# Moving the operands of the matmuls to different byte offsets modulo 512

### What does this kernel compute?

```python
scores = scale * x @ state.T;   a = softmax(scores);    xread = a @ state      # B,H = 8,8; S,Ns,D = 512,32,64
scores2 = scale * state @ x.T;  a2 = softmax(scores2);  sread = a2 @ x
x = concat([xread, sread], axis=2)        # as 8 * 544 rows of 512 values, float32
h = maximum(x @ w_in, 0.0)                # 512 -> 2048
x = h * h @ w_out                         # 2048 -> 512
a = x @ w1; b = x @ w2                    # 512 -> 1024, twice
out = (a * b @ w3) @ w_out2               # 1024 -> 1024 -> 512
```

### What was edited?

Two strips of 64 bytes, which nothing reads or writes, are put into SBUF: one before the aT tiles, one before the v tiles. The `line` strip behind them becomes 128 bytes shorter, so all that follows stays in place. The tiles laid by hand are moved to match. Start addresses modulo 512:

| tiles | before | after |
|---|---|---|
| X_hi, X_lo, GA, GB, top, a2T, x_hi, x_lo | 128 | 128 |
| aT_hi, aT_lo, s_odd | 128 | 192 |
| v_hi, v_lo (512 columns), bd_hi, bd_lo | 128 | 256 |
| v_hi, v_lo (256 columns), st_r, bd_r | 448 | 448 |
| E_s, G_s | 320 | 384 |
| x_tok_hi | 448 | 64 |

```diff
-    AT_AT = 86656
-    BD_AT = 139904
+    AT_AT = 86720
+    BD_AT = 140032
     SHIFT = 320
+    STEP = 64
-    ST_AT = 135808
-    V_AT = 111232
+    ST_AT = 135936
+    V_AT = 111360
...
+        gap_a = sb("gap_a", [P, STEP // 4])
         aT_hi = sb("aT_hi", [P, 2, HG, S], F32R)
         aT_lo = sb("aT_lo", [P, 2, HG, S], F32R)
         t1 = sb("t1", [P, 2, C])
         t2 = sb("t2", [P, 2, C])
+        gap_v = sb("gap_v", [P, STEP // 4])
         v_hi = sb("v_hi", [P, 4, C], F32R)
         v_lo = sb("v_lo", [P, 4, C], F32R)
...
-        spare = sb("line", [P, 48])
+        spare = sb("line", [P, 48 - 2 * STEP // 4])
...
-        E_s = [nc.alloc_sbuf_tensor_at(f"E_s{i}", [P, 2 * KM, C], F32R, offset=E_AT + i * 2 * KM * C * 4 - SHIFT)
+        E_s = [nc.alloc_sbuf_tensor_at(f"E_s{i}", [P, 2 * KM, C], F32R, offset=E_AT + i * 2 * KM * C * 4 - SHIFT + STEP)
                for i in range(2)]
-        G_s = nc.alloc_sbuf_tensor_at("G_s", [P, Q * HG, 2, C], F32R, offset=GA_AT - SHIFT)
-
-        x_tok_hi = nc.alloc_sbuf_tensor_at("x_tok_hi", [P, R, S], F32R, offset=E_AT + SHIFT - 512)
-        st_r = nc.alloc_sbuf_tensor_at("st_r", [P, KM, NT], F32R, offset=ST_AT + SHIFT)
-        bd_r = nc.alloc_sbuf_tensor_at("bd_r", [P, KM, NT], F32R, offset=BD_AT + SHIFT)
+        G_s = nc.alloc_sbuf_tensor_at("G_s", [P, Q * HG, 2, C], F32R, offset=GA_AT - SHIFT + STEP)
+
+        x_tok_hi = nc.alloc_sbuf_tensor_at("x_tok_hi", [P, R, S], F32R, offset=E_AT - STEP)
+        st_r = nc.alloc_sbuf_tensor_at("st_r", [P, KM, NT], F32R, offset=ST_AT + SHIFT - 2 * STEP)
+        bd_r = nc.alloc_sbuf_tensor_at("bd_r", [P, KM, NT], F32R, offset=BD_AT + SHIFT - 2 * STEP)
...
-            at = 0 if n == C else SHIFT // 4
+            at = 0 if n == C else (SHIFT - 2 * STEP) // 4
```

### What did one profiled run look like?

One profiled execution on the slowest core, in us unless ns is written; L12 is line 12 of the kernel. 1 busy time (PEld: TensorE's weight loads), 2 busy tenths in 40 slices (PEclk: granted clock), 3 DMA queues, 4 the chain that ended last, 5 costly groups with the idle time before them and its releaser, 6 DMA issues.

```text
span 1184.6 us, 15983 instructions
## 1 busy us (share of the span) xinstructions
PE 1180.8 (100%) x5737; PEld 997.3 (84%) x5737; DVE 808.5 (68%) x1242; ACT 556.3 (47%) x984; POOL 103.5 (9%) x147
## 2 busy tenths in 40 slices
PE   9999999999999999999999999999999999999999
PEld 7888888888888888888888988888888888888888
DVE  6888878686786967769544555784678468654562
ACT  6886656555555655556444432262226223521232
POOL 0001112121221202111000000000000000000000
PEclk9999999999999999999999999999999999999999
DMA  8798754534454435443220448546845774665454
GB/s 292 246 386 293 260 202 135 195 111 136 147 176 141 142 117 176 151 142 133 85 76 9 170 178 301 214 171 250 308 165 207 259 293 160 220 233 196 160 207 166
DMA packets 66787, 225.26 MB, mean 190 GB/s; under 512 B 7200, under 2 KB 10784, under 8 KB 58528
## 3 DMA queue, kind: packets, MB, share of 16 engines
q1 hardware_dynamic: 51568, 171.46, 41.1%
q0 software_dynamic: 15152, 52.96, 12.8%
HBM read 162.53 MB, written 61.87 MB: 189 GB/s over the span
## 4 chain that ended last, share of the span: by engine, by line
PE 100%; DVE 0%; issue 0%
PE ps_y L850 55%; PE ps_h L850 28%; PE ps_t L850 13%; PE ps_y L914 1%; PE ps_t L876 1%; PE ps_y L929 0%; PE ps_h L914 0%; PE ps_t L914 0%; PE ps_y L894 0%; PE ps_y L968 0%; DVE stT L1854 0%; DVE v_hi L1496 0%
## 5 line engine op out<-in xcount | busy, mean ns | idle before, releaser
L850 PE MATMUL ps_y<-v_hi,X_hi 128*128 128x512 f32 (+1 forms) x572 | 216.7, 379 | 0.0
L850 PE MATMUL ps_y<-v_hi,X_lo 128*128 128x512 f32 (+1 forms) x572 | 215.9, 377 | 0.0
L850 PE MATMUL ps_y<-v_lo,X_hi 128*128 128x512 f32 (+1 forms) x572 | 215.9, 377 | 0.0
L1499 DVE TENSOR_TENSOR t<-t 128x512 f32<-128x512 f32 (+1 forms) x144 | 94.9, 659 | 96.9 <-ACT t L1296 96.4
L1296 ACT ACTIVATE t<-ps_h 128x512 f32<-128x512 f32 (+1 forms) x144 | 82.5, 573 | 149.6 <-PE ps_h L850 147.8
L1195 ACT CAST v_hi<-t 128x512 fp32r<-128x512 f32 (+1 forms) x144 | 86.1, 598 | 117.5 <-DVE t L1499 113.2
L850 PE MATMUL ps_y<-X_hi,s_odd 128*128 128x512 f32 x448 | 140.8, 390 | 0.0
L1499 DVE TENSOR_TENSOR v_lo<-t,v_hi 128x512 fp32r<-128x512 f32 (+1 forms) x144 | 95.5, 663 | 52.5 <-ACT v_hi L1195 40.7
L850 PEld LDWEIGHTS ps_y<-v_hi,X_lo 128*128 128x128 f32 x572 | 107.5, 188 | 19.8
L850 PEld LDWEIGHTS ps_y<-v_lo,X_hi 128*128 128x128 f32 x572 | 107.5, 188 | 19.3
L850 PEld LDWEIGHTS ps_y<-v_hi,X_hi 128*128 128x128 f32 x572 | 107.5, 188 | 19.2
(11 more groups left out here) (286 smaller groups left out, 2324.9 us busy)
## 6 DMA issues: line engine op xcount, KB each, us to landing
top<-s_scratch SPq DMA_DIRECT2D x16, 1792.0 KB, 7.2
s_odd<-s_scratch SPq DMA_DIRECT2D x16, 1792.0 KB, 7.3
GA<-w_scratch SPq DMA_DIRECT2D x19, 1024.0 KB, 5.3
raw<-g_scratch SPq DMA_DIRECT2D x64, 256.0 KB
GB<-w_scratch SPq DMA_DIRECT2D x9, 1024.0 KB, 5.3
raw<-in_x_T SPq DMA_DIRECT2D x32, 256.0 KB
raw<-in_moe_w_in SPq DMA_DIRECT2D x32, 256.0 KB
raw<-in_x_tok SPq DMA_DIRECT2D x32, 256.0 KB
```

The costliest lines, as they stand in the source:

```text
L850: mm = nc.tensor.matmul(dst, w, m, start=first and n == 0, stop=last and n == 2, skip_group_check=onto)
L1499: return nc.vector.tensor_tensor(dst, a, b, op)
```

### How fast was the old version?

| | before |
|---|---|
| time, median of 3 runs | 1187.33 us |
| profiled execution, span | 1184.6 us |
| TensorE matmuls (PE) | 1180.8 us busy, 100% of the span, 5737 instructions |
| weight loads (PEld) | 997.3 us busy, 84%, 5737 instructions |
| VectorE (DVE) | 808.5 us, 68% |
| ScalarE (ACT) | 556.3 us, 47% |
| granted TensorE clock | 1.000 (mean of the span) |

### What was expected?

The prediction took TensorE, busy 1180.8 of 1184.6 us, to set the time. About 4,100 parted wide matmuls saving 2.2 ns each summed to 9 us, all on the path, and it forecast 1179 us, range 1171 to 1190.

### Faster or slower?

The kernel now needs 1.8% more time.

The kernel became slower: 1207.95 us, the median of 4 runs (1207.76 to 1208.21), against 1188.01 us for the kernel before beside it. The recorded ratio is 1.0175, with a 95% interval of 1.0163 to 1.0188 (the two medians by themselves divide to 1.0168).

What follows compares the result with a forecast made beforehand.

Steps and rivals of the forecast that it cites:

- What bounds the kernel: Whole kernel: TensorE, busy 1180.8 of 1184.6 us at clock 1.00, sets the time; only matmul pace can change it.
- Which matmuls are touched: Wide matmuls: offsets of about 4,100 of some 4,800 are parted; the 672 streaming X against top stay at zero.
- That hints that equal offsets make the weight load and the stream disturb each other: Attention read: means of 284 ns at zero bytes apart and 279 at 320 suggest a clash costing 2 to 5 ns.
- the wide and the narrow loss per matmul: Main loop and state stage: 13.4 ns lost per wide matmul, 11.2 per narrow; parting saves the difference, 2.2 ns each.
- Whether the new distances are good ones: Moved tiles: whether 64 and 128 bytes part operands as well as 192 and 320 do is shown by no row.
- The other side's price: Parted matmuls: new distances bring reads into step, another 2.2 ns each, 1196 us; slower by over 0.2% had chance 0.13.
- the hoped gain: About 4,100 parted wide matmuls: each saves 2.2 ns, 9 us in sum, all on the path.

### Why was the prediction wrong?

The prediction was 1179 us, 1171 to 1190, with 0.13 for slower by over 0.2%; the kernel took 1207.95 us. The main cause of the measured outcome: in a steady run of wide matmuls (512 columns) each takes 226.8 ns from start to start when the streamed and the standing tiles begin at the same byte modulo 256, and 229 to 234 ns otherwise. The kernel before had every wide pair at distance 0. The change parted about 4,100 of them, all on the engine that sets the end. X streamed against s_odd, 672 matmuls now 64 bytes apart, went from 226.9 to 233.3 ns, while X against top, not parted, stayed at 227.4; v against X, 1536 matmuls, went from 226.9 to 232.7.

- **What bounds the kernel: right.** The prediction said that only the pace of the matmuls could change the time. TensorE's busy time grew by 21.5 us and the span by 21.6, at a granted clock of 1.00 throughout.
- **Which matmuls are touched: right.** It named the 672 of X against top as those left alone, and they were.
- **The step that failed: "That hints that equal offsets make the weight load and the stream disturb each other", carried from 256-column products to 512-column ones.** The hint came from a group of the attention read with a mean duration of 284 ns at distance 0, beside one of 279 ns at 320 bytes. (The prediction has the roles there the wrong way round: x_lo and x_tok_hi are streamed and a2T stands, which leaves the size of the distance as it is.) That row was weak: it went to 281 ns after the change with neither of its tiles moved. For narrow products (256 columns) the hint holds in direction: with all of them put at distance 0 they went from 118.1 to 119.9 ns start to start and the kernel took 1188.34 us, a ratio of 1.0012 (1.0002 to 1.0021). For wide products the sign is the opposite one: parting their tiles cost 2 to 7 ns each instead of saving 2.2. The prediction took the wide and the narrow loss per matmul (13.4 and 11.2 ns above the bare columns) as the same loss with and without a clash. But those rows differed in two things, width and distance, and no row before showed a wide product at any distance but 0.
- **Whether the new distances are good ones: left open by the prediction, and the loss depends on it.** With aT, s_odd and v all moved by 256 bytes the kernel took 1186.63 us in a single run, and with v alone moved by 256 bytes 1187.14 us, ratio 1.0001. With aT and s_odd moved by 192 and v by 320 bytes, the two distances that the prediction read from the narrow products, it took 1200.20 us in a single run. So no distance in these runs makes wide products faster than before; the best is no loss.
- **The other side's price: too small.** It took the loss on that side to be as small as the hoped gain, 2.2 ns, and came to 1196 us. At a stream 64 bytes above the standing tile the loss is near that (229.0 ns), but at 128 bytes, or 64 below, it is 5 to 7 ns (232.0 to 233.6), and that is what v against X and X against s_odd got.
- **Rivals ruled out.** Moving every tile by 64 bytes changes nothing (1187.02 us, ratio 1.0001), so neither the alignment of a tile nor a strip by itself counts. Moving X along with aT and v brings X against s_odd back to 226.9 ns and makes X against top slow, 229.0 ns, at 1193.67 us. With v alone moved, X against s_odd stays at 226.9 ns while v against X goes to 232.0: the loss follows the pair of tiles and is not spread over the kernel.
- **The parts do not add up.** v alone cost 1.24%, aT and s_odd alone 1.37%, both together 1.75%. A disturbed pace is carried into the next group: with aT and s_odd alone, v against X, itself at distance 0, had a mean of 230.5 ns and took ten matmuls to return to 227. It was seen too with aT, GA and GB all 64 bytes above v and X, so that both products kept distance 0: v against X began at 232 ns and needed five matmuls. There the tile loaded ahead at the border of two groups is the one at a distance, and in two other runs the last wide matmul before a border was itself slow, 232 to 235 ns, though only the tile loaded beside it lay apart. Why the pace then takes several matmuls to recover is open.

### What carries over to other kernels?

When TensorE is busy without a pause with 512-column matmuls that each bring their own weight load, check where the streamed and the standing tiles begin modulo 256: here equal starts were worth 1.75% against a mixture of 64 and 128 bytes, and the cost shows only as a few ns between the starts of two matmuls, never as a wait. Do not carry a finding on layout from one matmul width to another; distance 0 was the fast one for 512 columns (226.8 ns against 229 to 234) and a slow one for 256 (119.9 against 118.1). And when tiles of one product are moved, look at the products before and after it as well, since the pace of one group runs over into the next.

### What did the runs show of the hardware?

The pace of 512-column matmuls by the distance of the streamed tile above the standing one, modulo 256, in ns from start to start, as means over a whole kernel. X and s_odd stand for the pair of which X is streamed; aT and v are streamed against tiles that were not moved. Distances of 160 and of less than 32 bytes were not measured.

| distance | ns | where |
|---|---|---|
| 0 | 226.7 to 226.9 | all wide pairs before; all of them with aT, s_odd and v moved by 256; all with every tile moved by 64 |
| 32 | 232.8 | aT moved by 32, against GA |
| 64 | 229.0 to 229.7 | X moved by 64, against top; v moved by 64 or by 320, against X; X against s_odd moved by 192 |
| 96 | 233.3 | v moved by 96, against X |
| 128 | 232.0 to 232.7 | v moved by 128, against X; X against s_odd moved by 384 |
| 192 | 233.3 to 233.6 | X against s_odd moved by 64 (the change); v moved by 448, against X |
| 224 | 233.2 | X against s_odd moved by 32 |

Groups of six matmuls (aT against G) scatter more: at 64 bytes they took 229.1 to 229.5 ns with X moved along and with the first strip alone, but 230.6 to 231.7 after the change and with aT and s_odd alone moved. These are losses on top of a weight load that itself does not change: its mean duration is 188 ns before and after.

The pace is not noise but a pattern. With the first strip alone (aT, s_odd and v all moved by 64) the matmuls of v against X take 229, 231 and 226 ns over and over. After the change they go through 232, 241, 233, 231, 231, 229, 230, 232, 241, each within 1 ns, in 97 of the 128 groups. Such a cycle is what two readers with a fixed step against each other would give; that they meet in the memory behind the tiles is argued from this, not shown.

For 256 columns the runs give a mean of 118.1 ns at the distances of the kernel before (mostly 192 and 320 bytes) and 119.9 at distance 0. But one such product, at the same 320 bytes and with neither tile moved, took 117.8 ns before and 113.3 with the first strip alone, so for them the distance is only part of the matter.

TensorE's two reads are described in the Trainium skill, page "SBUF — State Buffer", section "Who interferes with whom", as independent ports, one for the streamed operand and one for weight loads, with the rule that "PE and ACT never wait on anyone." By that rule the change would have left 1187 us as it was. The measurement decides otherwise: with no other engine changed, 226.9 ns became 233.3 by the distance of the two tiles alone. The two kinds of read may have ports of their own, but they do not go at a pace independent of each other.
